# Two reorderings inside the block loop of a fused attention and expert kernel: exponentials behind the magnitude on ACT, normalising behind the copies and x's low part on DVE

### What is the reference?

```python
# 1. attention, window of 128 and 4 sink keys; 2 batches, 8 heads, 768 positions, 64 wide
scores = scale * q @ k.T                      # masked
a = exp(scores - max(scores)); a = a / (sum(a) + 1e-9)
x = a @ v                                     # 1536 x 512
# 2. a layer with a rational activation, 512 -> 2048 -> 512
h = x @ w_in
P = a[0] + a[1]*h + a[2]*h**2 + a[3]*h**3
Q = 1 + |b[0]|*|h| + |b[1]|*h**2
x2 = (P / (Q + 1e-6)) @ w_out
# 3. top-1 of 8 experts: logits = x2 @ w_gate, softmax gate, capacity 384
out = gate * (relu(x2 @ w1[e]) @ w2[e])
```

### What does the change do?

On ACT, in each block, the magnitude (which waits for the block's hidden product) now stands in front of the two exponentials of the attention step, and in block 1 behind `x_high(FIRST)` as before. On DVE, the copy of routing (`tail_out`) comes first, then x's low part, and then the row inverse and the normalising. No instruction is added, removed or resized.

```diff
@@ block loop of ACT @@
             if tail_slot(i) and tail_slot(i)[1] == 0:
                 x2_out(tail_slot(i)[0])
-            if i in SCORE_OF and i:
-                exponent(SCORE_OF[i])
             if i == 1:
                 x_high(FIRST)
             magnitude(i)
+            if i in SCORE_OF and i:
+                exponent(SCORE_OF[i])
             if i == 0:
                 out_of_psum(FIRST)
             if i in TURN_OF and i > 1:
@@ block loop of DVE @@
             if i >= 1:
                 refine(i - 1)
                 quotient(i - 1)
+            if tail_slot(i):
+                tail_out(*tail_slot(i))
+            if i in TURN_OF and i > 1:
+                x_low(TURN_OF[i])
             if i in SCORE_OF and i:
                 row_inverse(SCORE_OF[i])
                 normalize(SCORE_OF[i])
-            if i in TURN_OF and i > 1:
-                x_low(TURN_OF[i])
-            if tail_slot(i):
-                tail_out(*tail_slot(i))
             numerator(i)
             if i < FB and i % 2:
                 weight_high(FB + i)
```

### Where does the old version spend its time?

How to read it: one execution, slowest core, us unless ns; L and a number is a source line. 1 busy time by engine, 2 the same in 40 slices (tenths; PEclk the granted TensorE clock), 3 DMA queues, 4 the chain that set the end, 5 groups by cost and what they waited for, 6 DMA issues and landing times.

```text
span 437.6 us, 8452 instructions
## 1 busy us (share of the span) xinstructions
PE 424.8 (97%) x2690; PEld 341.7 (78%) x2691; DVE 346.3 (79%) x996; ACT 286.2 (65%) x740; POOL 263.6 (60%) x297
## 2 busy tenths in 40 slices
PE   8998999999999999999999999999999999999994
PEld 5666878777887777777777787877888888879873
DVE  3777987997887979899878869999877789863454
ACT  6997776777766766767777766656586576663300
POOL 6996678787876534544554534554589766468301
PEclk9999899999999999999999999999999999999999
DMA  7994235932123111112212212000163100003001
GB/s 217 355 311 137 66 98 163 326 98 67 48 63 113 51 60 48 40 57 60 59 40 91 57 32 71 12 1 1 49 207 132 48 23 3 1 25 122 0 25 50
DMA packets 30077, 37.52 MB, mean 86 GB/s; under 512 B 3536, under 2 KB 21968, under 8 KB 30032
## 3 DMA queue, kind: packets, MB, share of 16 engines
q1 hardware_dynamic: 29552, 35.39, 25.3%
q0 software_dynamic: 480, 1.57, 1.1%
HBM read 29.87 MB, written 7.08 MB: 84 GB/s over the span
## 4 chain that ended last, share of the span: by engine, by line
PE 82%; DVE 8%; issue 3%; POOL 2%; ACT 2%; SPq 1%; DMA 1%; POOLq 0%; DVEq 0%
PE sc_odd L789 30%; PE y L789 29%; PE sc_even L789 11%; PE turned L789 6%; PE turned L828 5%; PE sc_even L895 1%; DMA qk_spare<-ah 1%; DVE h_num L1459 1%; DVE h_num L1457 1%; DVE prob L1413 1%; DVE h_num L1449 1%; PE y L828 1%; DVE sc_odd L1443 1%; DVE h_den L1440 1%; ACT h_num L1215 1%
## 5 line engine op out<-in xcount | busy, mean ns | idle before, releaser
L668 POOL TENSOR_SCALAR h_den<-h_inv,coef 128x384 f32<-128x384 f32 x64 | 48.5, 758 | 128.2 <-ACT h_inv L1208 127.8
L789 PE MATMUL sc_odd<-x_hi,w_hi 128*128 128x384 f32 x256 | 90.9, 355 | 0.3 <-issue 0.3
L789 PE MATMUL sc_odd<-x_hi,w_lo 128*128 128x384 f32 x256 | 86.6, 338 | 0.0
L789 PE MATMUL sc_odd<-x_lo,w_hi 128*128 128x384 f32 x256 | 86.4, 337 | 0.0
L789 PE MATMUL y<-w_hi,g_hi 128*128 128x512 f32 x192 | 80.0, 417 | 0.9 <-POOL g_lo L676 0.9
L789 PE MATMUL y<-w_lo,g_hi 128*128 128x512 f32 x192 | 75.4, 393 | 0.0
L789 PE MATMUL y<-w_hi,g_lo 128*128 128x512 f32 x192 | 75.3, 392 | 0.0
L671 POOL TENSOR_TENSOR h_den<-h_den,h_inv 128x384 f32<-128x384 f32 x64 | 68.4, 1068 | 5.3
L676 POOL TENSOR_TENSOR g_lo<-h_num,g_hi 128x384 fp32r<-128x384 f32 x64 | 65.7, 1026 | 4.2 <-ACT g_hi L1225 4.2
L1197 ACT ACTIVATE h_inv<-h_den,coef 128x384 f32<-128x384 f32 x64 | 39.5, 616 | 42.1 <-POOL h_den L671 41.7
L1147 ACT ACTIVATE prob<-prob,neg_max 112x244 f32<-112x244 f32 (+1 forms) x112 | 53.1, 478 | 15.0 <-DVE neg_max L1392 14.9
(11 more groups left out here) (242 smaller groups left out, 821.5 us busy)
## 6 DMA issues: line engine op xcount, KB each, us to landing
qk<-ah SPq DMA_DIRECT2D x40, 178.0 KB, 2.4
stage<-wh SPq DMA_DIRECT2D x26, 256.0 KB, 3.4
vs<-ah SPq DMA_DIRECT2D x48, 128.0 KB, 2.8
sw<-w SPq DMA_DIRECT2D x16, 256.0 KB, 2.7
result<-zeros SPq DMA_DIRECT2D x1, 3072.0 KB, 13.7
x_dram<-x2s SPq DMA_DIRECT2D x12, 256.0 KB, 2.3
spare<-wh SPq DMA_DIRECT2D x6, 256.0 KB, 4.5
qk_spare<-ah SPq DMA_DIRECT2D x8, 178.0 KB, 4.3
```

Of the source, the lines that this page charges most:

```text
L668: nc.gpsimd.tensor_scalar(h_den[:, s], u, coef[:, AB + 1:AB + 2], coef[:, AB:AB + 1], ALU.mult, ALU.add).then_inc(lin_ready, 1)
L789: return nc.tensor.matmul(dst, lhsT, rhs, start=start, stop=stop)
```

### How fast was the old version?

| | before |
|---|---|
| median of 3 runs | 439.95 us |
| lowest to highest | 438.58 to 440.31 us |
| the profiled execution: time, span | 439.39 us, 437.6 us |
| TensorE busy | 424.8 us (97%) |
| DVE busy | 346.3 us (79%) |
| ACT busy | 286.2 us (65%) |
| POOL busy | 263.6 us (60%) |
| mean granted TensorE clock | 0.994 |

### Faster or slower?

Run time went up by 4.1%.

| | before | after |
|---|---|---|
| median | 439.67 us (4 runs, 438.58 to 440.31) | 457.9 us (4 runs, 457.16 to 458.31) |
| ratio to before, 95% interval | | 1.0409 (1.0364 to 1.0453) |
| the profiled execution: time, span | 439.39 us, 437.6 us | 457.64 us, 455.9 us |
| TensorE busy | 424.8 us (97%) | 426.1 us (93%) |
| DVE busy | 346.3 us | 357.3 us |

The kernel became 18.2 us slower, at the same TensorE clock and with the same 8452 instructions. Two numbers of the table point to the cause: TensorE did the same work with gaps in it, and DVE was busy for 11.0 us more with an unchanged list of instructions. Some of the same instructions took longer. Single executions of several kernels here, some of the profiled ones among them, took 4 to 8 us longer than the rest; where the profiled one did, the text gives its time.

The account below looks back on a forecast made before the run. The prediction took TensorE to bound the kernel, busy 424.8 of 437.6 us. It added 1 us of waits for probabilities and 0.5 us in the first group to 439.95 us, about 441.4 us, range 438.6 to 445.5.

Parts of the forecast that it names:

- TensorE bounds these blocks: Where the change acts, TensorE is busy 424.8 of 437.6 us, so reordering ACT and DVE can only use up slack.
- The direction of each step: Block shown: exponentials end at about 214.2 instead of 212.1, x's low part follows, normalising ends at about 216.0 instead of 213.67.
- the term for TensorE's waits for the probabilities: Some 39 blocks with scores: waits of 0 to 0.15 us each, together about 1 us.
- The chain from the magnitude to the normalised probabilities: Block shown: magnitude at 212.66, exponentials twice 0.49 us, x's low part at about 214.7, inverse and normalising 0.67 us, ending about 216.0.
- The one wait of 0.4 us for probabilities: Whole span of the kernel before: TensorE's only wait for normalised probabilities, 0.4 us.
- The slack: Block shown: some 2 us before TensorE's turn at 215.95 shrink to about nothing; with routing about 0.3 us is left.
- The term for the first group: First group: a numerator 1 to 2 us later delays the weights' high and low parts, can cost 1 us; 0.5 summed.
- An earlier denominator: Where ACT is late, POOL starts the denominator 1 us earlier; in two or three first-group blocks this could give about 438 us.
- 1.5 for everything: Whole kernel: the added terms, 1 us for TensorE's waits and 0.5 us for the first group.

### Why was the prediction wrong?

The forecast was 441.4 us, with a range of 438.6 to 445.5; measured was 457.9. The main cause of the 18.2 us is that the change moved two DVE ops, the 112x2 addition of epsilon and the normalising, into the time in which POOL computes the denominator and the low part, and that DVE and POOL exclude each other there: an op of one that starts while such an op of the other runs is stretched until that has ended. The number that shows it: with these two ops written in forms that POOL doesn't hold (an accumulated sum that nobody reads is given out as well, and the normalising is two ops with one tensor input each), and nothing else changed, the kernel with both moves took 443.63 us, so 14.3 of the 18.2 us were gone, while the kernel before with the same forms took 438.28.

- That TensorE bounds these blocks and that reordering could only use up slack was right. TensorE's busy time stayed (424.8 and 426.1 us) and the loss stands in its waits, 16.4 us for normalised probabilities where it had been 0.4.
- The direction of each step was right: the exponentials end behind the magnitude (1.45 us behind its start in a usual block, where they had ended ahead of it), x's low part follows, then the inverse and the normalising, and TensorE's turn of the probabilities comes due at about the same moment.
- The step that failed is the term for TensorE's waits for the probabilities, "waits of 0 to 0.15 us each, together about 1 us" over 39 blocks. Measured were 17 waits of up to 2.1 us, together 16.4. The chain from the magnitude to the normalised probabilities was summed with lengths read where nothing collided, 0.67 us for the normalising, and the epsilon op was given no length of its own. In the median block the epsilon op took 0.58 us, and it reached 1.0; the normalising reached 1.5. For the usual block the sum came out right all the same, and that is luck: it put the end of the normalising 3.34 us behind the magnitude's start (measured median 3.29), because it put x's low part 0.42 us too late (2.04 us behind, median 1.62), which is just what the held epsilon op costs there (0.58 instead of 0.16). Eleven of the 17 waits, 11.7 of the 16.4 us, are in blocks where the normalising itself was stretched to over 0.9 us: in nine of them POOL's low part started just ahead of it, in two POOL's product of the denominator was under way. At 206.79 POOL started 0.08 us ahead of DVE and TensorE waited 0.86 us; at 213.89 it started 0.08 us behind and TensorE waited for none that the list of waits shows.
- The kernel before showed such holds already. The one wait of 0.4 us for probabilities, which the prediction took as a sign that there was room, came from a normalising that started behind POOL's product and took 1.35 us in the kernel before:

```profile
77.73 1.01 POOL L671 TENSOR_TENSOR h_den<-h_den,h_inv 128x384 f32<-128x384 f32 x1
77.90 1.35 DVE L1413 TENSOR_TENSOR prob<-prob,row_inv 112x488 f32<-112x488 f32 x1
```

- The slack was also read from one block and used for 39. Where the next block has no scores, the turn is due some 0.67 us earlier, which is what the scores' matmuls take ahead of it; four of the other six waits are of 0.67 or 0.68 us, and one is of 0.30. The last, 1.68 us, stands behind an epsilon op that POOL's low part held for its whole length (1.01 us).
- What the copies that now come earlier on DVE are worth was left out of the sum. With ACT's move alone the kernel took 463.66 us; DVE's move, though harmful by itself (449.48 us), takes 5.8 us of that off, because TensorE waits for x's low part and for routing's copies once the op in front of them is held.
- The term for the first group (0.5 us: a later high part of the weights on DVE, against a denominator that POOL starts earlier) is not what went wrong there. In the profiled executions the kernel took 7.8 us longer from the magnitude of block 0 to that of block 16 (96.6 against 88.8), but 6.5 of them are TensorE's waits for probabilities, and it waits there for nothing that the weights' low part feeds. No run separates the two parts of the term. An earlier denominator was to be had in few blocks only: already in the kernel before, ACT stood waiting for the hidden product in front of 48 of the 64 magnitudes (60 after).
- What is left with unheld forms, 443.63 against 438.28, is 5.4 us, where the prediction had 1.5 for everything. It is likely more than the plain lateness: the two ops that replace the normalising take 0.86 us and not 0.67, and that adds to a chain that TensorE waits for in twelve blocks; no run has unheld ops of the old length. ACT's move makes it (444.81 us with ACT's move and unheld forms); DVE's move with unheld forms costs nothing that can be measured (438.7 us). By the starts of the magnitudes in the profiled executions, 2.6 us of it are lost in blocks 0 to 16, 0.1 in 16 to 32, 3.0 in 32 to 48 and none behind.
- Nor do the runs separate a held DVE from a held POOL: the new forms free both, and POOL's busy time falls from 267.7 to 254.7 us with them. But it is DVE's op that TensorE waits for.

### What carries over to other kernels?

Before an op is moved in time, look at what the other of DVE and POOL will be doing at its new place. The length of an op in the old trace is its length in its old neighbourhood, and even an op of two elements took up to 1.0 us here. If one kind of op has a minimum of 0.16 us and a maximum of 1 us in a trace, as the epsilon op had in the kernel before already (0.159 and 0.955), compare its ends with those of POOL's ops: ends within 0.03 us of each other, again and again, point to a hold. Slack is to be read from the block with the least of it.

### What did the runs show of the hardware?

- Which DVE ops are held is a matter of their form. With both moves, a 112x2 tensor-scalar op with input and output in SBUF took up to 1.0 us instead of 0.16, and a product of two SBUF tensors up to 0.8 us beyond its 0.67. The reciprocal of the same 112x2 tile never took over 0.17 us, also with both moves and unheld forms, where it started inside a POOL op in 33 of 39 blocks; and x's low part in the block loop (one input in PSUM, one in SBUF) never over 0.28 us, though with both moves it started inside a POOL op all 40 times.
- The tensor-scalar form with an accumulated sum was never held: at most 156 ns for 112x2 and 470 ns for 112x244, plus a read of the accumulator of about 83 ns, part of which overlaps the op in front of it. The same section of the Trainium skill ("SBUF — State Buffer", "Who interferes with whom") excepts this form from the lock, and all four runs with it agree: the 112x2 op started inside a POOL op 122 times of 156, the 112x244 and 112x112 ops 237 times of 320, and none was stretched. Two such ops replace one of 0.67 us by about 0.86 us, and that was the better trade here.
- A start that is 0.08 us earlier or later decided which engine was held, and TensorE's wait with it: 0.86 us in one block, none in the other. This was so with POOL's product and its low part. With POOL's first op of the denominator, a tensor-scalar op, the recorded start doesn't decide as sharply: in the kernel before it started 0.04 and 0.11 us ahead of a normalising in two blocks (at 176.45 and 48.58) and was the one held all the same (1.16 and 1.15 us instead of 0.66). Why is not shown.
